# Attention values summed from a buffer per load, values loaded in 512-byte pieces, fewer ones-matmuls, batch 1's queries scaled by ScalarE, first weights prepared earlier

### What does this kernel compute?

```python
B, H, S, D = 2, 8, 576, 64;  factor = 4;  scale = 1/sqrt(D)
q_d, k_d, v_d = mean of q, k, v over groups of 4 positions      # 144 positions
out_d = sm_attn(q_d, k_d, v_d)
out_up = np.repeat(out_d, factor, axis=2)
scores = where(abs(i - j) < factor, scale * q @ k.T, -1e9)
attn = exp(scores - max); attn = attn / (sum(attn) + 1e-9)
attn_out = out_up + attn @ v
x = attn_out as (1152, 512)
x = (silu(x @ w_gate) * (x @ w_val)) @ w_out                    # 512 -> 1536 -> 512
P = exp(x @ r - max); 8 rounds of row and column normalisation
out = sum over e of P[:, e] * (relu(x @ w1[e]) @ w2[e])         # 512 -> 1024 -> 512
```

### Which lines change?

- The pooled values of each (batch, head half) get a raw buffer of their own (`v4[:, c]`), laid over `x_hi` and `x_lo`, with a semaphore each; their loads no longer wait for sums. ScalarE waits for the sums before it writes `x_hi`.
- `vw` and `vd` hold two heads side by side between two columns for the row sums, so a window's load writes 512 contiguous bytes a row and head pair, where before it was 256.
- Ones-matmuls: four ahead of the first scores and none and one behind units 0 and 1; before, two ahead and two behind each.
- Batch 1's queries are scaled by ScalarE at steps 14 and 15, after VectorE has pooled them unscaled and put the factor into the pooled scaling. VectorE scales the pooled queries of both batches.
- VectorE scales the first 120 columns of the first queries ahead of the rest.
- The first weight chunk loads as the second load of SyncE, and is prepared from step 2 (its sums from step 1) instead of step 4. Batch 0's loads no longer wait for all of `vw`'s set-up.

```diff
-        v4 = put("v4", [SDC, QC, POOL, DM // 2])
-        vw = put("vw", [KE, NT, H, V1])
-        vd = put("vd", [KE, QC, H, V1])
+        vw = put("vw", [KE, NT, PAIRS, 2 * V1])
+        vd = put("vd", [KE, QC, PAIRS, 2 * V1])
+        v4 = put("v4", [SDC, 2 * B, QC, POOL, DM // 2], F32, first)   # first: the address of x_hi
...
+        def with_sums(o):
+            return o[:, :, 0:2 * V1:2 * V1 - 1]
+        def heads_of(o):
+            return o[:, :, 1:2 * V1 - 1]
...
-        WARM_FIRST, WARM = 2, (2, 2)
+        WARM_FIRST, WARM = 4, (0, 1)
-        POOL_STEPS = [6, 8, 9, 10]
-        W_STEPS = [4, LOCALS + 3]
+        POOL_STEPS = [7, 8, 9, 10]
+        SCALE_STEPS = [5, 6]
+        Q_SCALE_STEPS = [LOCALS + DOWNS, LOCALS + DOWNS + 1]
+        W_STEPS = [2, LOCALS + 3]
...   loads (SyncE)
-                sp.wait_ge(v_sum, 3 * c) if c else None
-                sp.dma_start(vw[0:KW, t, :, 0:D], v[b, w0:w0 + KW, :].rearrange(
-                    "s (h d) -> s h d", h=H)).then_inc(v_load[t], 16)
+                else:
+                    sp.wait_ge(vw_set, 1 if t == 0 else 2)
+                sp.dma_start(heads_of(vw[0:KW, t]), v[b, w0:w0 + KW, :].rearrange(
+                    "s (p d) -> s p d", p=PAIRS)).then_inc(v_load[t], 16)
             load_queries(0, 0)
-            sp.wait_ge(vw_set, 3)
-            for t in range(2):
-                load_window(0, t)
+            load_chunk(0, CH, w_up[0])
+            load_window(0, 0)
+            load_window(0, 1)
             load_queries(0, 1)
             load_keys(0, 1)
-            load_chunk(0, CH, w_up[0])
-            for t in range(2, NT):
-                load_window(0, t)
+            load_window(0, 2)
             load_v4(0)
+            load_window(0, 3)
+            load_window(0, 4)
+            load_v4(1)
             for hh in range(2):
                 load_queries(1, hh)
                 load_keys(1, hh)
-            load_v4(1)
+                load_v4(2 + hh)
             load_chunk(1, CH, w_up[1])
-            load_v4(2)
             sp.dma_start(route_raw[:], w_route).then_inc(route_load, 16)
-            load_v4(3)
...   GpSimd
-            def scale_queries(hh):
-                pool.wait_ge(q_load[1][hh], 16)
-                nc.gpsimd.tensor_scalar(qt[:, 1, at, :], qt[:, 1, at, :], SCALE, None, ALU.mult
-                                        ).then_inc(q_scaled[1], 1)
             for hh in range(2):
-                sum_queries(hh, 2 * hh, qt, qd, q_scaled[0], hh + 1)
+                sum_queries(hh, 2 * hh, qt, qd, q_scaled[0], hh + 2)
                 sum_queries(hh, 2 * hh + 1, kt, kd, k_load[0][hh], 16)
-                scale_pooled(hh)
-                sum_values(hh)
-                scale_queries(hh)
+            for c in range(2):
+                sum_values(c)
             sum_values(2)
             sum_values(3)
...   ScalarE
+            def scale_queries(hh):
+                act.wait_ge(q_load[1][hh], 16)
+                act.wait_ge(pooled[1], 2 * hh + 1)
+                nc.scalar.activation(qt[:, 1, at, :], qt[:, 1, at, :], ACT.Copy, scale=SCALE).then_inc(q_scaled[1], 1)
...
+                if s in Q_SCALE_STEPS:
+                    scale_queries(Q_SCALE_STEPS.index(s))
                 if s == Q_STEP:
                     act.wait_ge(down_added, DOWNS)
+                    act.wait_ge(v_sum, 4 * 2 * B)
...   VectorE
-                if keys:
-                    dve.wait_ge(k_load[1][hh], 16)
-                else:
-                    dve.wait_ge(q_scaled[1], hh + 1)
+                dve.wait_ge((q_load, k_load)[keys][1][hh], 16)
...
-            def scale_pooled(hh):
+            def scale_pooled(b, hh):
+                factor = (1.0 if b == 0 else SCALE) / (POOL * POOL)
...
-            scale_queries(0)
+            scale_queries(0, slice(0, QT))
+            scale_queries(0, slice(QT, S))
             for s in steps:
...
                 if s == 1:
-                    scale_queries(1)
+                    scale_queries(1, slice(0, S))
...
+                if s in SCALE_STEPS:
+                    scale_pooled(0, SCALE_STEPS.index(s))
```

More of the change, by code:

```diff
@@ L95, in put @@
             return tensor
+        first = at[0]
         x_hi = put("x_hi", [P, KD, N], F32R)
@@ L141, in build @@
         mask = put("mask", [P, len(OFFSETS), KW], BF16)
+        v4 = put("v4", [SDC, 2 * B, QC, POOL, DM // 2], F32, first)
+        assert at[0] <= first + 2 * KD * N * 4
         w1b_hi = put("w1b_hi", [P, 7 * W2X], F32R, after_sums + B * PAIRS * S * 4)
@@ L176, in build @@
         q_scaled = [sem(f"q_scaled{b}") for b in range(B)]
-        filled = sem("filled")
         vw_set = sem("vw_set")
@@ L181, in build @@
         v_load = [sem(f"v_load{t}") for t in range(NT)]
-        v4_load = sem("v4_load")
+        v4_load = [sem(f"v4_load{c}") for c in range(2 * B)]
         zeroed = sem("zeroed")
@@ L188, in build @@
         pooled = [sem("pooled_by_pool"), sem("pooled_by_dve")]
-        qd_scaled = [sem("qd_scaled_by_pool"), sem("qd_scaled_by_dve")]
+        qd_scaled = [sem(f"qd_scaled{b}") for b in range(B)]
         scores_ready = sem("scores_ready")
@@ L360, in load_v4 @@
                 heads = slice(hh * DM // 2, (hh + 1) * DM // 2)
-                sp.wait_ge(v_sum, 3 * c) if c else None
                 for kc in range(QC):
                     rows = slice(kc * S // QC, (kc + 1) * S // QC)
-                    sp.dma_start(v4[:, kc], v[b, rows, heads].rearrange("(p r) n -> p r n", r=POOL)
-                                 ).then_inc(v4_load, 16)
+                    sp.dma_start(v4[:, c, kc], v[b, rows, heads].rearrange("(p r) n -> p r n", r=POOL)
+                                 ).then_inc(v4_load[c], 16)
             def load_chunk(n, cols, src):
@@ L451, in _ @@
             pool.wait_ge(vd_set, 1)
-            nc.gpsimd.memset(vd[96:KE, 0, :, D:V1], POOL * EPS).then_inc(vd_set, 1)
+            nc.gpsimd.memset(with_sums(vd[96:KE, 0]), POOL * EPS).then_inc(vd_set, 1)
             pool.wait_ge(vd_set, 2)
-            nc.gpsimd.memset(vd[96:KW, 0, :, D:V1], 0.0).then_inc(vd_set, 1)
+            nc.gpsimd.memset(with_sums(vd[96:KW, 0]), 0.0).then_inc(vd_set, 1)
             pool.wait_ge(vd_set, 3)
-            nc.gpsimd.memset(vd[0:SDC, :, :, D:V1], float(POOL)).then_inc(vd_set, 1)
@@ L458, in scale_queries @@
-            def scale_queries(hh):
-                at = slice(2 * hh, 2 * hh + 2)
-                pool.wait_ge(q_load[1][hh], 16)
-                nc.gpsimd.tensor_scalar(qt[:, 1, at, :], qt[:, 1, at, :], SCALE, None, ALU.mult
-                                        ).then_inc(q_scaled[1], 1)
+            for kc in range(QC):
+                nc.gpsimd.memset(with_sums(vd[0:SDC, kc]), float(POOL)).then_inc(vd_set, 1)
             def sum_values(c):
                 b, hh = divmod(c, 2)
-                pool.wait_ge(v4_load, 16 * QC * (c + 1))
+                pool.wait_ge(v4_load[c], 16 * QC)
@@ L467, in sum_values @@
                 for kc in range(QC):
-                    nc.gpsimd.tensor_tensor(v4[:, kc, 0:2], v4[:, kc, 0:2], v4[:, kc, 2:4], ALU.add).then_inc(v_sum, 1)
-                pool.wait_ge(v_sum, 3 * c + 2)
+                    nc.gpsimd.tensor_tensor(v4[:, c, kc, 0:2], v4[:, c, kc, 0:2], v4[:, c, kc, 2:4],
+                                            ALU.add).then_inc(v_sum, 1)
+                pool.wait_ge(v_sum, 4 * c + 2)
                 if b > 0:
                     pool.wait_ge(o_ready, LOCALS + 2 * (hh + 1))
[L472 to L475, removed]
+                for kc in range(QC):
+                    nc.gpsimd.tensor_tensor(heads_of(vd[0:SDC, kc, 2 * hh:2 * hh + 2]),
+                                            v4[:, c, kc, 0, :].rearrange("p (g d) -> p g d", g=2),
+                                            v4[:, c, kc, 1, :].rearrange("p (g d) -> p g d", g=2),
+                                            ALU.add).then_inc(v_sum, 1)
@@ L518, in exponentials @@
                 last.then_inc(e_ready, 1)
+            def scale_queries(hh):
+                at = slice(2 * hh, 2 * hh + 2)
+                act.wait_ge(q_load[1][hh], 16)
+                act.wait_ge(pooled[1], 2 * hh + 1)
+                nc.scalar.activation(qt[:, 1, at, :], qt[:, 1, at, :], ACT.Copy, scale=SCALE).then_inc(q_scaled[1], 1)
             def copy_transposed(u):
@@ L883, in normalise @@
                 n, _ = shape(u)
-                o = ps[0:n, bank(u) + O_BANK, 0:HALF * V1].rearrange("p (h d) -> p h d", h=HALF)
-                r = rs[0:n, u % 2, :]
-                nc.vector.reciprocal(r.unsqueeze(2), o[:, :, D:V1]).then_inc(r_ready, 1)
+                o = ps[0:n, bank(u) + O_BANK, 0:HALF * V1].rearrange("p (g d) -> p g d", g=2)
+                r = rs[0:n, u % 2, :].rearrange("p (g j) -> p g j", g=2)
+                nc.vector.reciprocal(r, with_sums(o)).then_inc(r_ready, 1)
                 dve.wait_ge(r_ready, u + 1)
@@ L890, in normalise @@
                     dve.wait_ge(xt_ready, u - 1)
```

(47 more changed lines are left out.)

### What did one profiled run look like?

One profiled execution on the slowest core, in us unless ns is written; L12 is line 12 of the kernel. 1 busy time (PEld: TensorE's weight loads), 2 busy tenths in 40 slices (PEclk: granted clock), 3 DMA queues, 4 the chain that ended last, 5 costly groups with the idle time before them and its releaser, 6 DMA issues.

```text
span 1077.0 us, 17870 instructions
## 1 busy us (share of the span) xinstructions
PE 1058.1 (98%) x6857; PEld 967.2 (90%) x6857; DVE 617.4 (57%) x1051; ACT 427.5 (40%) x781; POOL 37.1 (3%) x42
## 2 busy tenths in 40 slices
PE   8898999999999999999999999999999999999998
PEld 5687999999999989988998998899899889989987
DVE  4887788774767565653644455364445536445532
ACT  4586445443655322531532253153234315323421
POOL 4620000000000000000000000000000000000000
PEclk9899999999999999999999999999999999999999
DMA  8250011012212100310210030021013002101011
GB/s 264 66 150 2 20 41 60 30 60 89 98 60 79 60 20 20 99 40 1 69 68 19 19 102 34 0 78 58 19 26 110 19 0 79 57 19 39 19 39 49
DMA packets 28503, 58.77 MB, mean 55 GB/s; under 512 B 12204, under 2 KB 14508, under 8 KB 28460
## 3 DMA queue, kind: packets, MB, share of 16 engines
q1 hardware_dynamic: 28316, 57.59, 17.1%
q10 hardware_dynamic: 144, 0.59, 0.1%
HBM read 55.81 MB, written 2.36 MB: 54 GB/s over the span
## 4 chain that ended last, share of the span: by engine, by line
PE 91%; DVE 3%; POOL 2%; issue 1%; ACT 1%; SPq 1%; DMA 1%; DVEq 0%; ACTq 0%; POOLq 0%
PE ps L1536 44%; PE ps L1417 44%; SPq L384 1%; DMA v<-v 1%; POOL qt L461 1%; PE ps L1488 1%; ACT e_t L516 1%; POOL v L468 1%; PE ps L1443 0%; PE ps L1493 0%; PE ps L1460 0%; DVE nm L879 0%; PE ps L1467 0%; DVE x_lo L872 0%; POOL half L483 0%
## 5 line engine op out<-in xcount | busy, mean ns | idle before, releaser
L1417 PE MATMUL ps<-w_hi,h_hi 128*128 128x512 f32 x576 | 224.9, 390 | 0.5 <-DVE h_lo L1279 0.5
L1417 PE MATMUL ps<-w_lo,h_hi 128*128 128x512 f32 x576 | 224.2, 389 | 0.0
L1417 PE MATMUL ps<-w_hi,h_lo 128*128 128x512 f32 x576 | 224.2, 389 | 0.0
L1536 PE MATMUL ps<-x_hi,w_hi 128*128 128x288 f32 x688 | 204.0, 296 | 0.7 <-DVE h L1315 0.4
L1536 PE MATMUL ps<-x_lo,w_hi 128*128 128x288 f32 x688 | 203.3, 296 | 0.0
L1536 PE MATMUL ps<-x_hi,w_lo 128*128 128x288 f32 x688 | 202.2, 294 | 0.0
L773 ACT ACTIVATE h_hi<-h 128x1024 fp32r<-128x1024 f32 (+1 forms) x80 | 77.2, 975 | 240.0 <-PE ps L1417 217.1
L1291 DVE SCALAR_TENSOR_TENSOR acc<-ps,prob_e,acc 128x512 f32<-128x512 f32 x63 | 47.2, 750 | 191.1 <-PE ps L1417 191.1
L1536 PE MATMUL ps<-s_hi,w_hi 128*128 128x288 f32 x516 | 153.2, 297 | 3.5 <-ACT u L672 2.2
L1536 PE MATMUL ps<-s_hi,w_lo 128*128 128x288 f32 x516 | 152.9, 296 | 0.0
L1536 PE MATMUL ps<-s_lo,w_hi 128*128 128x288 f32 x516 | 152.7, 296 | 0.0
(11 more groups left out here) (185 smaller groups left out, 1359.5 us busy)
## 6 DMA issues: line engine op xcount, KB each, us to landing
raw<-w SPq DMA_DIRECT2D x64, 512.0 KB, 3.5
raw<-w_up SPq DMA_DIRECT2D x12, 512.0 KB, 4.8
raw<-w_out SPq DMA_DIRECT2D x16, 384.0 KB, 3.1
vw<-v SPq DMA_DIRECT2D x10, 252.0 KB
qt<-qT SPq DMA_DIRECT2D x4, 576.0 KB, 6.0
v<-v SPq DMA_DIRECT2D x8, 288.0 KB
out<-acc SPq DMA_DIRECT2D x9, 256.0 KB, 2.0
kt<-kT SPq DMA_DIRECT2D x3, 576.0 KB, 7.4
```

Source lines behind the costliest of these rows:

```text
L1417: done = nc.tensor.matmul(dst, a, b, start=first and n == 0, stop=last and n == len(terms) - 1)
L1536: done = nc.tensor.matmul(ps[:, bank + sub, 0:MC], a, b, start=fresh and n == 0, stop=n == len(terms) - 1, skip_group_check=True)
```

### What were the times without the change?

| what | value |
|---|---|
| median of three runs | 1078.75 us (1077.45 to 1081.29) |
| the profiled execution: its own time, its span | 1079.5 us, 1077.0 us |
| TensorE busy | 1058.1 us, 98% of the span |
| VectorE busy | 617.4 us, 57% |
| ScalarE busy | 427.5 us, 40% |
| GpSimd busy | 37.1 us, 3%, all of it in the first 70 us |
| large matmuls L1417 and L1536, share of the chain that ended last | 44% and 44% |
| mean granted clock of TensorE | 0.995 of full speed |

### What did the forecast say?

In the first 95 us the attention chain through TensorE, VectorE and ScalarE was taken to bound, not TensorE's limit. -3.4 - 2.8 - 0.3 + 1.0 = -5.5 us, from 1078.75 to 1073.2 us; 8 in 10 between 1068.0 and 1077.5.

### What happened to the run time?

New time over old: 0.9952, so close to no change.

| | kernel before | changed kernel |
|---|---|---|
| median | 1080.69 us (ten runs) | 1075.03 us (ten runs, 1072.77 to 1077.60) |
| ratio, 95% interval | 1 | 0.9952 (0.9935 to 0.9969) |
| span of the profiled execution | 1077.0 us | 1071.8 us |
| GpSimd busy | 37.1 us | 28.4 us |
| VectorE busy | 617.4 us | 617.2 us |

The changed kernel is 0.48% faster, 5.2 us; 5.5 us were forecast. The time itself lies 1.8 us above the forecast 1073.2 us, as the kernel before took 1080.69 us over ten runs and not the 1078.75 us of three that the forecast started from. Which parts of the sum hold is another matter, and the trace of the changed kernel raises the question at once.

A forecast was written before the change was run, and what follows sets the result against it.

The forecast's parts named there:

- ones-matmuls (3.4 us): Between scores of units 0, 1 and 2: fewer ones-matmuls save 3.9 us, less about 0.5 us VectorE wait for late queries.
- GpSimd's scaling (2.8 and 0.3 us off): Batch 1's queries: 2.8 us off a slowed VectorE subtraction, 0.3 us off VectorE's wait for the second scaling.
- ScalarE's scaling (1.0 us added): Among the pooled units: two instructions of 128x1152, estimated at 1 us each, about half felt, 1 us added.
- The mechanism named in the forecast: First weights: a VectorE subtraction of 128x512 took 3.52 us while GpSimd scaled queries, beside 0.69 us for its like later.
- That nothing behind the attention gives the lead back: Behind the first 95 us TensorE runs 9 tenths or more full, so the -5.5 us reaches the end whole.
- the four weight sums, counted as only moved and not added: VectorE's four weight sums now stand between units 1 and 2; moved only, so no time was added for them.
- The warning that a collision comes back with GpSimd's other sums: Part of the 2.8 us comes back if GpSimd's other sums meet VectorE's subtraction instead; no size given.
- The forecast's way to a slower kernel: TensorE idles for late queries, clock halves over some units; with ScalarE's scalings, about 1081 us; chance of slower overall 0.09.
- That loads with buffers of their own gate little: Loads with buffers of their own end earlier but gate little; no time was counted for them.

### Why was the prediction right, and where it was not?

The forecast was 5.5 us faster, 1073.2 us, from ones-matmuls (3.4 us), GpSimd's scaling (2.8 and 0.3 us off) and ScalarE's scaling (1.0 us added). Measured: 5.2 us by the ratio 0.9952. That the sum is right is luck: the term for the ones-matmuls, which was too large, met the one for GpSimd's scaling, which was too small.

**Main cause: GpSimd no longer scales batch 1's queries.** With that part alone on the kernel before, the ratio was 0.9959 (4.4 us faster); with that part alone undone in the changed kernel it was 0.9991. The mechanism named in the forecast holds. A VectorE instruction with two inputs in SBUF that starts while a long GpSimd scaling runs is held until the scaling has ended: 3.52 us for a subtraction of 128x512 in the kernel before, 3.10 us for one of 128x256 with the scaling given back, against 0.69 and 0.42 us. A scaling whose result nothing read held VectorE for 2.54 us in the same way, and with the scaling cut into four pieces, the same work in sum, the subtraction took 0.68 us and the kernel's ratio was 0.9943; VectorE's waits for the scaled queries were in that run too, so they are not the cause. The Trainium skill, page "SBUF — State Buffer", section "Who interferes with whom", says that a VectorE instruction with two SBUF inputs contends with a GpSimd instruction that reads SBUF, and that a `tensor_reduce` does not. The trace agrees with both: a reduction of 128x1152 took 1.34 us beside the scaling as elsewhere. Two inputs are not the only case: a VectorE `tensor_scalar` of 128x288 with one input took 1.06 us instead of 0.30 beside the scaling that nothing read.

**Its size was too small:** net 2.1 us forecast (2.8 and 0.3 off, 1.0 added), 4.4 us measured alone. The missing part seems to go with the granted clock. In the kernel before, while VectorE is held, TensorE idles for exponentials (3.41 us before unit 6's transposes), and then runs some units at 1.2 instead of 2.4 GHz (a unit's scores took 1.20 us for 0.69). Among the executions at a mean granted clock of 0.997 or more, the kernel before had a median span of 1076.45 us (8 of 52) and the one with ScalarE's scaling alone 1074.2 us (10 of 14): 2.2 us, what the forecast had. The other half is that such executions became common; the median granted clock went from 0.994 to 0.9975. This split was read from the runs afterwards and no run was made for it, so it is a reading and not shown. The clock also fell without any help of the scaling: in the run with the scaling given back to GpSimd it had fallen to half by 19 us, before the first scaling began at 23.75 us. The changed kernel's fell as well, to 0.85 from 20 to 30 us.

**ScalarE's instructions were sized about right, and less of them was felt.** The two took 1.18 and 1.17 us where 1 us each was estimated. The lead over the kernel before shrank from 6.0 us at unit 15 to 5.3 us at unit 18 and was 5.8 us again from unit 20 on: 0.2 to 0.7 us for the 1.0 counted. That nothing behind the attention gives the lead back held nearly: it was 5.8 us at the last unit, and the span of the whole kernel was 5.2 us shorter.

**The step that failed is the 3.4 us for the ones-matmuls** (3.9 us off for fewer of them between the first units, less 0.5 us for VectorE waiting for late queries). With the old ones put back in the changed kernel the ratio was 0.9945, no slower than the changed kernel, where 0.998 was due. Unit 1 did gain: its row maximum came 3.1 us earlier than with the old ones. But VectorE then waited 1.94 us for the queries' second half, now loaded behind the first weight chunk, and with the old ones it did not wait at all, so 1.05 us was left at unit 2. That went by unit 5: the five subtractions of weights took 5.60 us where they took 3.66 us with the old ones, as more of them now met GpSimd's value sums. With the old ones the clock also stayed at full speed (median 0.998 against 0.995 over the executions); what that is worth was not separated.

**A second step failed: the four weight sums, counted as only moved and not added.** They took 3.8 us where they now stand, beside GpSimd's query sums, and 1.7 us in their old place, so 2.1 us were added. They are why unit 2 was 0.4 us later than in the kernel before. The warning that a collision comes back with GpSimd's other sums was in the forecast, but for the subtraction and not for these sums, and with no price. In the two traces the five subtractions took 2.8 us less than before, and the sums gave 2.1 us of it back.

**The forecast's way to a slower kernel was there in part.** It was that fewer ones-matmuls leave TensorE idle, its clock falls to half over some units, and the kernel ends near 1081 us. TensorE did idle, 2.96 us, and its granted clock was 0.85 from 20 to 30 us. It did not outweigh the rest.

**The place of the weight work had no price of its own in the forecast, and its place at step 2 or step 4 made no difference.** With the first weights prepared two steps later, as before, the ratio was 0.9939. Unit 2's row maximum then came at 12.00 us instead of 16.07, and unit 10's 1.3 us later than the changed kernel's (41.06 against 39.78): in the later place the sums took 4.13 us, slow beside GpSimd again.

**Loads.** They did end earlier (DMA share 0.18 from 60 to 70 us, 0.89 before). That loads with buffers of their own gate little was also borne out as far as tried: all parts but the scaling together gave 0.9991, which cannot be told from 1. They were not tried one by one. Neither did the larger pieces shorten the loads: over the first 75 us packets under 512 bytes fell from 10683 to 604, while the queue's share stayed at 57%. The Trainium skill, page "DMA: Bandwidth & Descriptors", section "Specifications", puts the least transfer for line rate at 512 bytes; no gain from it shows here in that share.

### What carries over to other kernels?

Look at what VectorE's instructions on SBUF run beside, those with two inputs first: where a GpSimd instruction is long, either give its work to another engine or cut it into short pieces, which here gave back the same time. A lead of one unit is worth only what the next wait on the same engine leaves of it, so follow a saving through the next two units (the load it will now meet, the work that moves into the gap) before it enters a sum. Work that is only moved has to be priced anew for what it will run beside. Where the engine that idles is TensorE, the clock can add to a stall's price, and a single profile can mislead by several microseconds.

### What was not expected of the hardware?

- GpSimd instructions that nothing waits for and whose result nothing reads still hold VectorE: a subtraction took 2.54 us in place of 0.69. The kernel's time with two of them was 2.3 us longer (0.9973 against 0.9952), but the intervals overlap, so that cost is not shown.
- The holding goes both ways, and the one that starts first keeps its time: VectorE's subtraction began at 25.08 us and took its 0.68 us, and the GpSimd piece of 128x288 that began at 25.09 us took 1.45 us, where the others took about 0.9 us.
- TensorE's granted clock fell after short idle times: with the scaling given back to GpSimd it fell to 0.50 about 1 us after an idle time of 3.29 us and stayed there until about 32 us. Mean granted clocks of one kernel's executions ran from 0.990 to 0.997 and their spans from 1081.1 to 1073.7 us (scaling given back to GpSimd), more than the whole change is worth.
